# Attention masks made once and copied into the score banks by ScalarE, with another order of the loads and lists of the attention stage

## What was changed

Before, each of the eight pairs opened its score banks with two mask matmuls. Now TensorE makes the local mask once (two matmuls) and the strided one once (one matmul) in the output banks; ScalarE copies the local one straight into the banks of pairs 0 and 1, keeps both masks in SBUF, and lays them into the banks of pairs 2 to 7; the score matmuls accumulate onto that. The sums S1 and S3 of the first weights go from VectorE to GpSimd. The sum over the exponentials is cut off from the reciprocal, so that other work stands between them. q and k of pairs 3 to 6 are issued earlier against the weights and values, and the lists of all four compute engines in attention are reordered; TensorE's filling matmuls are one fewer and lie in other banks.

```diff
@@ loads (SyncE)
             landed_qk(2)
+            load_qk(3)
             load_a(0, (2, 3))
-            load_qk(3)
             landed_v(0)
+            load_qk(4)
+            landed_qk(3)
             load_v(1)
             landed_a(4)
+            load_qk(5)
+            landed_qk(4)
             load_v(2)
-            landed_qk(3)
-            load_qk(4)
             landed_v(1)
-            load_qk(5)
+            load_v(3)
+            landed_qk(5)
+            load_qk(6)
             landed_v(2)
-            load_v(3)
-            landed_qk(4)
-            load_qk(6)
-            landed_qk(5)
             load_qk(7)
@@ GpSimd
+            def first_sum(k):
+                if k == S1:
+                    pool.wait_ge(s_raw_a, 64)
+                    ins = nc.gpsimd.tensor_tensor(s_form[:, 0, :, :], raw_a[:, 2, :, :], raw_a[:, 3, :, :], ALU.add)
+                else:
+                    ins = nc.gpsimd.tensor_tensor(s_form[:, 2, :, :], raw_a[:, 0, :, :], raw_a[:, 2, :, :], ALU.subtract)
+                ins.then_inc(s_s, 1)
...
             normalised(1)
+            first_sum(S1)
+            wa_low(0, A11)
             normalised(2)
-            wa_low(0, A11)
-            wa_low(0, A12)
+            first_sum(S3)
             normalised(3)
-            wa_low(0, S2)
             x_low(0, B11)
             normalised(4)
-            wa_low(0, S3)
-            wa_low(0, A22)
             normalised(5)
+            wa_low(0, A12)
+            wa_low(0, S2)
             normalised(6)
             x_low(0, B21)
+            wa_low(0, S3)
             normalised(7)
-            wa_low(0, S1)
             x_low(0, T3)
             x_low(0, T4)
+            wa_low(0, A22)
+            wa_low(0, S1)
             x_low(0, T1)
             x_low(0, B22)
             wa_low(0, S4)
@@ ScalarE
+            def keep_masks(local):
+                act.wait_ge(s_mask, 1 if local else 2)
+                nc.scalar.activation(laid_local[:, :] if local else laid_strided[:, :], masks_of(local), ACT.Copy)\
+                    .then_inc(s_kept_mask, 1)
+
+            def lay_mask(n):
+                if n < 2:
+                    act.wait_ge(s_mask, 1)
+                    nc.scalar.activation(scores_of(n), masks_of(True).rearrange("p (g k) -> p g k", k=KW), ACT.Copy)\
+                        .then_inc(s_laid, 1)
+                    return
+                act.wait_ge(s_less, n - 1)
+                act.wait_ge(s_kept_mask, 1 if is_local(n) else 2)
...
+                nc.scalar.activation(scores_of(n), src, ACT.Copy).then_inc(s_laid, 1)
...
+            lay_mask(0)
+            lay_mask(1)
+            keep_masks(True)
+            keep_masks(False)
             exps(0)
+            lay_mask(2)
             exps(1)
+            lay_mask(3)
             pT_copy(0, 0)
+            exps(2)
             pT_copy(0, 1)
             wa_high(0, A11)
-            exps(2)
+            lay_mask(4)
             att_out(0)
...
@@ VectorE
             scores_max(1)
             scores_less(1)
+            total(0)
             recip(0)
+            scores_max(2)
+            total(1)
             recip(1)
-            scores_max(2)
             scores_less(2)
-            first_sum(S1)
-            first_sum(S3)
+            scores_max(3)
+            total(2)
+            scores_less(3)
             recip(2)
...
@@ TensorE
+            def masks_alone(local):
+                if local:
+                    for h0, h1 in ((0, 2 * BANK_GROUPS), (2 * BANK_GROUPS, 2 * LOCAL_GROUPS)):
+                        ins = nc.tensor.matmul(ps[:, OBANK + h0 // (2 * BANK_GROUPS), 0:(h1 - h0) * KW], across[0][:, :],
+                                               mask_local[:, h0:h1, :], start=True, stop=True)
+                else:
+                    pe.wait_ge(s_kept_mask, 1)
+                    ins = nc.tensor.matmul(ps[:, OBANK, 0:SW], across[1][:, :], mask_strided[:, :], start=True, stop=True)
+                ins.then_inc(s_mask, 1)
...
                 if n in (0, LOCAL_PAIRS):
                     pe.wait_ge(s_const, LOCAL_CONSTANTS if local else CONSTANTS)
-                for h0, h1 in ((0, 2 * BANK_GROUPS), (2 * BANK_GROUPS, 2 * g)):
-                    mask = mask_local[:, h0:h1, :] if local else \
-                        mask_strided[:, :].unsqueeze(1).to_broadcast([P, h1 - h0, SW])
-                    nc.tensor.matmul(scores_of(n)[:, h0:h1, :], across[0 if local else 1][:, :], mask,
-                                     start=True, stop=False, skip_group_check=True)
+                    masks_alone(local)
+                pe.wait_ge(s_laid, n + 1)
...
             scores(2, idle=5)
-            prob_transposes(0, 0, idle=5)
+            prob_transposes(0, 0, idle=4)
             prob_transposes(0, 1)
+            scores(3)
             prob_transposes(1, 0)
             outputs(0)
             prob_transposes(1, 1)
-            scores(3)
+            scores(4)
             outputs(1)
             prob_transposes(2, 0)
             prob_transposes(2, 1)
-            scores(4)
             scores(5)
-            outputs(2)
             prob_transposes(3, 0)
             prob_transposes(3, 1)
+            outputs(2)
             scores(6)
             outputs(3)
             prob_transposes(4, 0)
             prob_transposes(4, 1)
+            product(0, M1, [0])
+            product(0, M1, [1])
             scores(7)
-            product(0, M1, [0])
-            outputs(4)
             prob_transposes(5, 0)
             prob_transposes(5, 1)
-            product(0, M1, [1])
+            outputs(4)
             outputs(5)
```

More of the change, by code:

```diff
@@ L164, in attention_then_mlps @@
         share = at("share", [P, 2, CT], at_share)
+        laid_local = at("laid_local", [P, 2 * LOCAL_GROUPS * KW], at_share)
+        laid_strided = at("laid_strided", [P, SW], at_share + 2 * LOCAL_GROUPS * KW * 4)
         rows_out = at("rows_out", [P, 12, D], at_xf_hi)
@@ L223, in attention_then_mlps @@
         s_fill = sem("s_fill")
+        s_mask = sem("s_mask")
+        s_kept_mask = sem("s_kept_mask")
+        s_laid = sem("s_laid")
         s_pT_ps = sem("s_pT_ps")
@@ L922, in exps, with masks_of @@
                 nc.scalar.activation(p_ap, p_ap, ACT.Exp, scale=SCALE).then_inc(s_exp, 1)
+            def masks_of(local):
+                if local:
+                    return ps[:, OBANK:OBANK + 2, :].rearrange("p b n -> p (b n)")[:, 0:2 * LOCAL_GROUPS * KW]
+                return ps[:, OBANK, 0:SW]
+            def keep_masks(local):
[10 more added lines that the diff above has]
+                act.wait_ge(s_kept_mask, 1 if is_local(n) else 2)
+                if is_local(n):
+                    src = laid_local[:, :].rearrange("p (g k) -> p g k", k=KW)
+                else:
+                    src = laid_strided[:, :].unsqueeze(1).to_broadcast([P, 2 * GROUPS, SW])
+                nc.scalar.activation(scores_of(n), src, ACT.Copy).then_inc(s_laid, 1)
             def pT_copy(n, h):
@@ L968, in x_high, with first_product @@
                 nc.scalar.activation(xf_hi[:, c, k, :, :], src, ACT.Copy).then_inc(s_xf_hi, 1)
-            def first_product(t):
-                for u in range(2):
+            def first_product(t, units=(0, 1)):
+                for u in units:
                     act.wait_ge(s_m, products(t, M1, u))
@@ L1110, in _ @@
             nc.scalar.activation(warm[:, :], ones[:, 0:1].bitcast(F32), ACT.Exp)
+            lay_mask(0)
+            lay_mask(1)
+            keep_masks(True)
+            keep_masks(False)
             exps(0)
+            lay_mask(2)
             exps(1)
+            lay_mask(3)
             pT_copy(0, 0)
+            exps(2)
             pT_copy(0, 1)
             wa_high(0, A11)
-            exps(2)
+            lay_mask(4)
             att_out(0)
             pT_copy(1, 0)
+            lay_mask(5)
             pT_copy(1, 1)
+            exps(3)
             wa_high(0, A12)
-            wa_high(0, S2)
-            wa_high(0, S3)
-            exps(3)
+            exps(4)
             att_out(1)
             x_high(0, B11)
+            lay_mask(6)
             pT_copy(2, 0)
             pT_copy(2, 1)
-            exps(4)
+            wa_high(0, S2)
+            pT_copy(3, 0)
+            exps(5)
             att_out(2)
-            pT_copy(3, 0)
             pT_copy(3, 1)
-            exps(5)
+            lay_mask(7)
+            wa_high(0, S3)
             att_out(3)
-            wa_high(0, A22)
+            exps(6)
             pT_copy(4, 0)
             pT_copy(4, 1)
-            exps(6)
-            wa_high(0, S1)
+            first_product(0, [0])
+            wa_high(0, A22)
+            first_product(0, [1])
+            pT_copy(5, 0)
             x_high(0, B21)
             att_out(4)
-            pT_copy(5, 0)
             pT_copy(5, 1)
@@ L1144, in _ @@
             x_high(0, T2)
-            first_product(0)
+            wa_high(0, S1)
+            pT_copy(6, 0)
             att_out(5)
-            pT_copy(6, 0)
```

(63 more changed lines are left out.)

## The program it belongs to

```python
scores = scale * np.matmul(q, k.transpose(0, 1, 3, 2))        # 2 x 8 heads, 576 x 576, head_dim 64
mask_local = (rel >= 0) & (rel < stride)                      # stride 32
mask_strided = (rel >= 0) & (pos[None, :] % stride == pos[:, None] % stride)
scores = np.where(masks[None, :, :, :], scores, -1000000000.0)
scores = scores - np.max(scores, axis=-1, keepdims=True)
attn = np.exp(scores)
attn = attn / (np.sum(attn, axis=-1, keepdims=True) + 1e-09)
x = np.matmul(attn, v)                                        # then rows of 1152 tokens x 512
h = np.maximum(x @ w_in, 0.0)                                 # 512 x 2048
x = h * h @ w_out
...
out += p[:, e:e + 1] * (np.maximum(x @ w1[e], 0.0) @ w2[e])   # four experts, 512 x 1024 x 512
```

## The kernel as it stood

| | before |
|---|---|
| median of 3 runs | 607.88 us (607.62 to 610.39) |
| profiled execution | 607.38 us, span 605.6 us |
| TensorE busy | 592.1 us (98%) |
| VectorE busy | 479.7 us (79%) |
| ScalarE busy | 353.1 us (58%) |
| GpSimd busy | 225.6 us (37%) |
| 35 to 40 us: TensorE, VectorE, ScalarE, GpSimd busy | 5.00, 4.82, 4.48, 4.90 of 5 us |
| DMA engines busy, 15 to 20 us / 40 to 45 us | 0.96 / 0.14 |
| granted clock of TensorE, every stretch of 5 us up to 95 us | 1.00 |

### Its profile

The page is one execution under the profiler, slowest core; times in us unless marked ns, Lnnn a source line. Parts: engine busy times, 40 slices in busy tenths (PEclk is TensorE's granted clock), DMA queues, the critical chain, the costliest instruction groups (busy, mean ns, idle before and its releaser), DMA issues.

```text
span 605.6 us, 12792 instructions
## 1 busy us (share of the span) xinstructions
PE 592.1 (98%) x4858; PEld 583.1 (96%) x4858; DVE 479.7 (79%) x814; ACT 353.1 (58%) x675; POOL 225.6 (37%) x181
## 2 busy tenths in 40 slices
PE   8899999999999989999999999999999999999996
PEld 6799999999999989999999999999999999999996
DVE  6787595746837898959987987987987987987795
ACT  2688373514523754466575676676676666667544
POOL 5697944550560746363203303303303303302000
PEclk9999999999999999999999999999999999999999
DMA  7853020220310211001102202202202202100005
GB/s 259 271 189 139 2 71 2 72 69 2 110 70 2 71 69 70 1 29 63 63 28 71 70 2 90 71 19 70 71 1 90 70 21 71 70 1 2 1 0 158
DMA packets 17500, 39.39 MB, mean 65 GB/s; under 512 B 2720, under 2 KB 2976, under 8 KB 17440
## 3 DMA queue, kind: packets, MB, share of 16 engines
q1 hardware_dynamic: 17360, 38.43, 18.8%
q10 hardware_dynamic: 80, 0.15, 0.1%
HBM read 36.19 MB, written 2.38 MB: 64 GB/s over the span
## 4 chain that ended last, share of the span: by engine, by line
PE 88%; DVE 6%; DMA 3%; issue 1%; SPq 1%; ACT 1%; ACTq 0%; DVEq 0%
PE ps L2039 29%; PE ps L2041 28%; PE ps L2040 28%; DMA k_buf<-in_k 3%; DVE fc_lo L1596 1%; PE ps L2027 1%; DVE h_raw L1590 1%; PE ps L1982 1%; PE ps L1995 1%; DVE acc L1635 1%; DVE acc L1623 1%; DVE acc L1655 1%; DVE t_form L1424 0%; DVE k_buf L1671 0%; PE ps L2207 0%
## 5 line engine op out<-in xcount | busy, mean ns | idle before, releaser
L2039 PE MATMUL ps<-xf_hi,wa_hi 128*128 128x288 f32 x672 | 199.8, 297 | 2.7 <-DVE xf_lo L1393 1.7
L2040 PE MATMUL ps<-xf_lo,wa_hi 128*128 128x288 f32 x672 | 198.2, 295 | 0.0
L2041 PE MATMUL ps<-xf_hi,wa_lo 128*128 128x288 f32 x672 | 197.7, 294 | 0.0
L2039 PE MATMUL ps<-fc_hi,wc_hi 128*128 128x288 f32 x448 | 132.9, 297 | 0.7 <-DVE ps L1655 0.5
L2040 PE MATMUL ps<-fc_lo,wc_hi 128*128 128x288 f32 x448 | 132.2, 295 | 0.0
L2041 PE MATMUL ps<-fc_hi,wc_lo 128*128 128x288 f32 x448 | 131.7, 294 | 0.0
L2039 PEld LDWEIGHTS ps<-xf_hi,wa_hi 128*128 128x128 f32 x672 | 125.9, 187 | 3.9 <-issue 3.4
L2041 PEld LDWEIGHTS ps<-xf_hi,wa_lo 128*128 128x128 f32 x672 | 126.5, 188 | 0.0
L2040 PEld LDWEIGHTS ps<-xf_lo,wa_hi 128*128 128x128 f32 x672 | 126.1, 188 | 0.0
L1596 DVE TENSOR_TENSOR fc_lo<-h_raw,fc_hi 128x576 fp32r<-128x576 f32 x112 | 84.7, 775 | 17.8 <-ACT fc_hi L1051 17.7
L2039 PEld LDWEIGHTS ps<-fc_hi,wc_hi 128*128 128x128 f32 x448 | 83.9, 187 | 1.4 <-issue 1.4
(11 more groups left out here) (126 smaller groups left out, 1013.9 us busy)
## 6 DMA issues: line engine op xcount, KB each, us to landing
raw_a<-in_wa SPq DMA_DIRECT2D x48, 256.0 KB, 3.6
raw_c<-in_wc SPq DMA_DIRECT2D x16, 512.0 KB, 4.1
raw_b<-in_wb SPq DMA_DIRECT2D x8, 512.0 KB, 5.1
q_buf<-in_q SPq DMA_DIRECT2D x8, 288.0 KB, 3.9
share<-shares_row SPq DMA_DIRECT2D x8, 288.0 KB, 3.1
result<-rows_out SPq DMA_DIRECT2D x12, 192.0 KB, 2.3
k_buf<-in_k SPq DMA_DIRECT2D x15, 144.0 KB, 3.7
v_loc<-in_v_near SPq DMA_DIRECT2D x4, 512.0 KB, 3.8
```

The costliest lines, as they stand in the source:

```text
L2039: nc.tensor.matmul(dst, a_hi, b_hi, start=first, stop=False, skip_group_check=True)
L2040: nc.tensor.matmul(dst, a_hi, b_lo, start=False, stop=False, skip_group_check=True)
L2041: return nc.tensor.matmul(dst, a_lo, b_hi, start=False, stop=last, skip_group_check=True)
```

## On the chip

Slower: a run takes 0.83% more time than it did.

The changed kernel takes 612.85 us (median of 7 runs, 611.01 to 615.32) against 607.98 us before (7 runs, 606.80 to 610.39). The ratio is 1.0083, with a 95% interval of 1.0067 to 1.0100: slower by 0.8%, some 4.9 us.

What follows compares the result with a forecast made beforehand. The first 51 us were to set the gain: TensorE alone 2.9 + 3.4 - 1 = 5.3 us shorter, but GpSimd allowing only 0.9 + 1.5 = 2.4 us, so likeliest 605.5 us, range 602.8 to 608.4 us.

Steps and rivals of the forecast that it cites:

- the sum for TensorE: TensorE in the first 51 us: 2.9 us of load waits plus 3.4 us of mask work, less 1 us: 5.3 us shorter.
- TensorE's waits for loads: TensorE's front waits, 2.3 us for k and 0.6 us for values: most of these 2.9 us would go.
- The masks: Eight mask matmul pairs on TensorE, 4.2 us, would shrink to about 0.8 us, saving 3.4 us.
- The charge of 1 us for the start: At the start, a copy before the first scores and exponentials queued behind the kept masks: 1 us lost.
- GpSimd as a limit: GpSimd's last low half of the first weights, despite two more sums, would allow only 0.9 + 1.5 = 2.4 us gain.
- The way named as strongest to the slower side: ScalarE's 7 us more delays copies and high halves; front grows 3.5 us, 611.4 us; slower by over 0.5% got 0.08.

## Review

### Why the prediction was wrong

**The main cause.** The new order of the engines' lists costs the time. Put alone into the kernel before, without the new loads and with every mask by matmul as before, the new lists made 614.73 us of 609.80 (ratio 1.0082, 1.0056 to 1.0109), as much as the whole change (1.0083, 1.0067 to 1.0100). TensorE's list of the attention work is the costliest of them that was tried alone: 613.49 us of 607.36 (ratio 1.0093, 1.0071 to 1.0116). It sets work that must wait ahead of work that is ready. Two such places are in the trace of that run: the scores of pair 3 waited 2.39 us for their k in front of transposes and outputs, and the outputs of pair 5, right behind those of pair 4, waited 1.50 us for ScalarE's copies of their probabilities; in the kernel before, transposes and half a product stood between the two outputs and there was no wait. In the changed kernel the first of these waits is gone, with the earlier loads, and the second is there with 1.45 us, for the output banks that ScalarE and VectorE empty.

**The second part of it is the clock.** In the profiled execution of the changed kernel, stops of 1.02 and 1.45 us within 4 us were followed by a granted clock of 0.50, 1.2 GHz in place of 2.4, for 3.4 us (0.50 in each stretch of 1 us from 41 to 44 us); before, every stretch there had 1.00. That is 1.7 us of lost pace. With filling matmuls in the stop, the profiled execution kept 1.00 from 35 to 45 us. The Trainium skill (TensorE: Matmul & The Clock Gate, Part 1) describes the same two levels, set by how busy TensorE has been of late; the rows here agree as to the levels. Not every stop was followed by the lower one: behind the 2.26 us for a k load in the kernel before the clock stayed at 1.00, behind the 2.39 us with TensorE's list alone it fell to 0.50. Over the timed runs the mean granted clock was 0.9959 in the changed kernel and 0.9937 with TensorE's list alone, against 0.9988 to 0.9995 in the runs of the kernel before. Where TensorE sets the pace, 0.9995 - 0.9937 of 611 us is 3.5 of the 6.1 us that its list alone cost (an estimate from these means).

**The step that failed** was the sum for TensorE: waits and mask matmuls taken away, 1 us added for the start, 5.3 us shorter, of which the forecast let GpSimd grant 2.4 us, for 605.5 us. It priced what the change removed and took the new order of the lists as free. There was no term for it in either sum, and the lists alone measured 4.9 us of loss. The diff showed the outputs of pairs 4 and 5 back to back, and each of them writes the same two banks, which ScalarE and VectorE empty in between.

**The other terms.**

- That TensorE's waits for loads would go was right in the whole change: neither the 2.3 us for k nor the 0.6 us for values is among its waits. The new loads alone in the kernel before gave nothing, though: 610.62 us against 609.80; TensorE's wait for values grew from 0.6 to 2.94 us.
- The masks. TensorE did lose their matmuls, but with each pair's masks put back on TensorE, and everything else as changed, the kernel took 612.09 us, the same within the intervals. The charge of 1 us for the start was too small: the scores of pair 2 began at 13.74 us, before at 10.54, 3.2 us later. Not all of this is the change's. The 72 score matmuls of pairs 0 and 1 took 3.91 us here, but 2.40 us in the profiled execution with filling matmuls in the later stop, whose list is the same up to there; in that one the scores of pair 2 began at 11.99 us, 1.45 us later than before. The timeline of ScalarE in the changed kernel shows what the first exponential waits for:

```profile
12.24 0.22 ACT L949 ACTIVATE laid_strided<-ps 128x54 f32<-128x54 f32 x1 [4.17 <-PE ps L2029]
12.35 0.73 ACT L938 ACTIVATE raw_prob<-raw_prob 128x640 f32<-128x640 f32 x1
12.98 0.71 ACT L965 ACTIVATE ps<-laid_strided 128x648 f32<-128x648 f32 x1
```

  The copy of the strided mask waits 4.17 us for a matmul that TensorE's list holds behind its fillers, and the first exponential, whose scores VectorE had ready at 11.1 us, stands behind that copy. With the masks of pairs 0 and 1 by matmul again the scores of pair 2 began at 11.2 us and the kernel still took 613.14 us (it leaves part of the masks out), so the start alone is not what sets the time; loads were waited for instead.
- GpSimd as a limit was right in kind and wrong in sign. The forecast let it end 1.5 us earlier. Its new list with the two sums alone made the kernel before 0.5% slower (610.46 us against 607.36, ratio 1.0048, 1.0030 to 1.0067): the last low half ended at 53.0 us in place of 48.95, and the last product waited for it. In the changed kernel it ended at 53.9 us (52.54 + 1.31), 0.5 us ahead of its product, which was late for the other reasons. So it stands close behind TensorE's stops: in the profiled executions with half a product put into the stop, with filling matmuls there, and with the masks of pairs 0 and 1 by matmul, the low half ended at 56.35, 52.01 and 53.84 us and its product began 0.10 to 0.11 us later, behind stops of TensorE of at most 0.65 us.
- The way named as strongest to the slower side, that ScalarE's longer list holds back copies and each lay adds a hop, with 611.4 us, came out nearest in time, but by luck. Its waits are in the trace, 4.0 us of TensorE for ScalarE's copies, where the kernel before had none. As a main cause the runs do not bear it out: without any lay the time was the same.

**What stays open.** How the loss of the changed kernel divides between TensorE's list and GpSimd's, and which of the moves in TensorE's list costs how much. That TensorE's is the larger part there too is argued from the two lists put in alone, not shown. Filling the stop between the two outputs with half a product (612.12 us) or with idle matmuls (612.93 us) gained nothing that the spread of 4 to 5 us lets one see; in the profiled execution of either, GpSimd's last low half was the next to be waited for, and in the first another stop had come up. TensorE's list put back alone in the whole change made 622.33 us, since ScalarE's list no longer fitted it (7.9 us of waits for its copies), so the cause could not be undone in one piece. The same holds the other way: TensorE's list alone in the kernel before met loads and a ScalarE list made for another order, so part of its 0.93% may be that misfit. The parts do not add up either: TensorE's list 0.93%, GpSimd's 0.48%, the loads 0.20%, all together with the masks 0.83%.

### What to carry to other kernels

A list that is put in another order is a change of its own: for each place where two items now touch, look up what the second waits for and which engine empties what the first filled. Price lists of several engines together, since they fit only each other, and look which engine is the next limit, and how close behind, before filling one stop. Where TensorE sets the pace, a stop costs itself and, in some cases here, a slower clock behind it. Removed work counts only if the engine that is relieved is not then stopped for what replaces it.

### What the runs showed of the hardware

- A pause of TensorE that nothing in the trace releases, in the middle of one set of output matmuls: 1.02 us within 72 of them in the changed kernel, 2.22 us within 44 with half the first product moved. In the second case the pause lasted from 31.44 to 33.66 us, and a load of instructions ran at its start (31.3 to 32.3 us, queue, packets, MB, share of 16 engines):

```profile
q8 instruction: 1, 0.02, 5.8%
```

  That TensorE waited for its instructions is an inference from that; no run isolated it. The Trainium skill (Runtime: NRT & Kernel Launch, Instruction fetch mechanics) says that instructions arrive in blocks over a DMA queue of the sequencer's own and that this is mostly hidden; if that is what the pause was, 2.2 us of it were not hidden here.
- A slower pace can stand in the records without the clock row showing it: the first eight fillers of the changed kernel took 3.78 us, 0.47 us each, and five of the same shape at 10.76 us took 1.42 us, 0.28 us each, both in stretches shown as 1.00. So did the 72 score matmuls that took 3.91 us in one execution and 2.40 us in another. At the start the durations say more than the row.
- A copy of 128x640 to 128x648 by ScalarE from SBUF into the score banks took 0.70 to 0.73 us; an exponential of that width took 0.73 to 0.76 us.
